# One chunk of each slot's first output projection as three fp32r products, with scales held in registers

**Profile.** One profiled execution on the slowest core, in us unless ns is written; L12 is line 12 of the kernel. 1 busy time (PEld: TensorE's weight loads), 2 busy tenths in 40 slices (PEclk: granted clock), 3 DMA queues, 4 the chain that ended last, 5 costly groups with the idle time before them and its releaser, 6 DMA issues.

```text
span 1227.1 us, 14141 instructions
## 1 busy us (share of the span) xinstructions
PE 1208.0 (98%) x4401; PEld 767.8 (63%) x4401; DVE 1030.4 (84%) x1033; ACT 1093.0 (89%) x1225; POOL 481.5 (39%) x300
## 2 busy tenths in 40 slices
PE   8889999999999999999999999999999999999998
PEld 2767666666666666666666666666666666666665
DVE  3698989888988988988898898898889889888850
ACT  4489999999999999999999999999999999999973
POOL 0002444344434434434443443444344344344345
PEclk9899999999999999999999999999999999999999
DMA  8840000000000000000000000000000000000000
GB/s 316 298 128 25 1 9 9 0 8 8 0 8 8 0 8 8 8 0 8 8 0 8 8 0 8 8 8 0 8 8 0 8 8 8 0 8 9 1 9 16
DMA packets 8891, 30.06 MB, mean 24 GB/s; under 512 B 1128, under 2 KB 5032, under 8 KB 6952
## 3 DMA queue, kind: packets, MB, share of 16 engines
q1 hardware_dynamic: 8872, 29.82, 6.7%
HBM read 23.42 MB, written 6.39 MB: 24 GB/s over the span
## 4 chain that ended last, share of the span: by engine, by line
PE 93%; DVE 4%; issue 1%; DMA 1%; ACT 1%; SPq 0%; POOL 0%; DVEq 0%; ACTq 0%
PE acc L498 27%; PE acc L442 26%; PE hid L470 7%; PE hid L472 7%; PE hid L471 7%; PE hid L430 7%; PE hid L431 7%; PE acc L364 1%; PE hid L340 1%; DVE work L742 1%; DVE work L730 1%; DVE work L760 1%; PE hid L348 1%; DMA work<-kT 0%; PE hid L325 0%
## 5 line engine op out<-in xcount | busy, mean ns | idle before, releaser
L802 POOL TENSOR_TENSOR work<-work 128x960 f32<-128x960 f32 x208 | 371.4, 1786 | 528.7 <-DVE work L760 516.0
L442 PE MATMUL acc<-work,wout_sb 128*128 128x480 f32 x832 | 371.8, 569 | 3.1 <-DVE work L760 3.1
L498 PE MATMUL acc<-work,wout_sb 128*128 128x480 f32 x832 | 368.3, 565 | 0.7 <-DVE bias L755 0.7
L730 DVE TENSOR_TENSOR work<-work,hid 128x960 f32<-128x960 f32 x208 | 240.0, 1154 | 86.4 <-ACT work L575 83.9
L760 DVE SCALAR_TENSOR_TENSOR work<-work,coef 128x960 f32<-128x960 f32 x208 | 252.4, 1214 | 34.0 <-ACT work L597 34.0
L742 DVE SCALAR_TENSOR_TENSOR work<-work,coef_den 128x960 f32<-128x960 f32 x208 | 264.1, 1270 | 0.0
L735 DVE SCALAR_TENSOR_TENSOR work<-work,coef,hid 128x960 f32<-128x960 f32 x208 | 252.5, 1214 | 6.5
L589 ACT ACTIVATE work<-work,c_den,coef_den 128x960 f32<-128x960 f32 x208 | 248.6, 1195 | 2.0 <-DVE work L742 2.0
L594 ACT ACTIVATE work<-hid 128x960 f32<-128x960 f32 x208 | 203.4, 978 | 50.2 <-PE hid L472 50.2
L575 ACT ACTIVATE work<-hid,coef 128x960 f32<-128x960 f32 x208 | 240.7, 1157 | 0.0
L470 PE MATMUL hid<-x_hi,win_hi 128*128 128x480 f32 x416 | 237.5, 571 | 0.0
(11 more groups left out here) (92 smaller groups left out, 618.3 us busy)
## 6 DMA issues: line engine op xcount, KB each, us to landing
outT<-y_out SPq DMA_DIRECT2D x26, 240.0 KB, 2.0
work<-v SPq DMA_DIRECT2D x6, 1024.0 KB, 7.1
work<-qT SPq DMA_DIRECT2D x12, 480.0 KB, 3.5
work<-kT SPq DMA_DIRECT2D x5, 1024.0 KB, 7.4
w_in_sb<-w_in SPq DMA_DIRECT2D x2, 1024.0 KB, 12.9
wout_sb<-w_out SPq DMA_DIRECT2D x2, 1024.0 KB, 6.7
work<-kT SPq DMA_DIRECT2D x2, 256.0 KB, 3.5
work<-kT SPq DMA_DIRECT2D x1, 512.0 KB, 6.1
```

The lines of the kernel that those rows point to most:

```text
L442: mm = nc.tensor.matmul(acc1[:, 0:TILE], wout1_sb[:, 2 * po + c, :], ubuf[:, (j - LAG_OUT1) % U_BUFS, c, :], start=(po == 0 and c == 0), s ...
L498: mm = nc.tensor.matmul(acc2[:, 0:TILE], wout2_sb[:, 2 * po + c, :], rbuf[:, (j - LAG_OUT2) % R_BUFS, c, :], start=(po == 0 and c == 0), s ...
L730: nc.vector.tensor_tensor(u, u, h, ALU.mult).then_inc(v_ready, 1)
L802: nc.gpsimd.tensor_tensor(r, r, r, ALU.mult).then_inc(sq_ready, 1)
```

**Starting point.**

| stretch of the span | PE busy | DVE busy | ACT busy | POOL busy | granted clock of PE |
|---|---|---|---|---|---|
| whole span, 1227.1 us | 98% | 84% | 89% | 39% | 0.994 |
| 600 to 700 us (steady part) | 100.00 us | 87.20 us | 93.11 us | 41.35 us | 1.00 |
| 100 to 150 us (first tiles) | 49.34 us | 48.23 us | 48.44 us | 13.77 us | 0.97 |

**Reference program.**

```python
# 1. attention through 49 agents
agent_v = softmax(scale * agents @ k.T) @ v
x = softmax(scale * q @ agents.T) @ agent_v
# 2. first layer, 2048 hidden units: a quotient of polynomials
h = x @ w_in
P = a[0] + a[1]*h + a[2]*h**2 + a[3]*h**3
Q = 1 + abs(b[0])*abs(h) + abs(b[1])*h**2
x = (P / (Q + 1e-6)) @ w_out
# 3. second layer, 2048 hidden units
r = maximum(x @ w_in2, 0)
out = (s * r*r + b) @ w_out2
```

**Change tried.** The second chunk of each slot's first output projection is no longer one float32 product. Its activations g are rounded to fp32r (`g_hi`, on ScalarE in even slots and on VectorE in odd ones), GpSimd makes the rest (`g_lo`) after its square, and TensorE adds hi\*hi, lo\*hi and hi\*lo, with weights split once at the start. The first output projection lies four slots behind in place of three. ScalarE's scales a3 and b1 come from registers, and the constant bias of L589 is given as a number.

```diff
-LAG_OUT1 = 3
+LAG_OUT1 = 4
+LAG_SPLIT = 2
...
+G_BUFS = 4
+W1_SPLIT_SLOT = 2
...
+        def as_register(eng, name, column):
+            reg = eng.alloc_register(name)
+            eng.reg_load(reg, column[0:1, :].bitcast(I32))
+            return reg
...
 # TensorE
                 if runs(first, LAG_OUT1):
...
-                    for c in range(2):
-                        mm = nc.tensor.matmul(acc1[:, 0:TILE], wout1_sb[:, 2 * po + c, :], ubuf[:, (j - LAG_OUT1) % U_BUFS, c, :],
-                                              start=(po == 0 and c == 0), stop=(po == PAIRS - 1 and c == 1))
-                    mm.then_inc(out1_done, 1)
+                    x = acc1[:, 0:TILE]
+                    nc.tensor.matmul(x, wout1_sb[:, 2 * po, :], ubuf[:, (j - LAG_OUT1) % U_BUFS, 0, :], start=(po == 0), stop=False)
+                    pe.wait_ge(ghi_even if j % 2 == LAG_OUT1 % 2 else ghi_odd, half_count(tile, j, LAG_OUT1))
+                    nc.tensor.matmul(x, wout1_hi[:, po, :], g_hi[:, gb, :], start=False, stop=False)
+                    nc.tensor.matmul(x, wout1_lo[:, po, :], g_hi[:, gb, :], start=False, stop=False)
+                    pe.wait_ge(glo_ready, at(1 - LAG_OUT1))
+                    nc.tensor.matmul(x, wout1_hi[:, po, :], g_lo[:, gb, :], start=False, stop=(po == PAIRS - 1)).then_inc(out1_done, 1)
 # ScalarE
                     nc.scalar.activation(ubuf[:, j % U_BUFS], hid1[:, j % 2, :, 0:TILE], ACT.Identity,
-                                         scale=A3, bias=A2).then_inc(u_ready, 1)
+                                         scale=a3, bias=A2).then_inc(u_ready, 1)
+                if runs(first, LAG_SPLIT) and j % 2 == LAG_SPLIT % 2:
+                    act.wait_ge(g_ready, at(1 - LAG_SPLIT))
...
+                    nc.scalar.activation(g_hi[:, (j - LAG_SPLIT) % G_BUFS, :], ubuf[:, (j - LAG_SPLIT) % U_BUFS, 1, :],
+                                         ACT.Copy).then_inc(ghi_even, 1)
                 if runs(first, LAG_OUT1) and last_of_tile(j, LAG_OUT1):
...
-                    nc.scalar.activation(q, q, ACT.Ln, scale=B1_SAFE, bias=c_den[:, 0:1]).then_inc(ln_ready, 1)
+                    nc.scalar.activation(q, q, ACT.Ln, scale=b1_safe, bias=DEN_BIAS).then_inc(ln_ready, 1)
...
+                if first == W1_SPLIT_SLOT:
+                    act.wait_ge(wout1_landed, 16)
+                    nc.scalar.activation(wout1_hi[:], wout1_odd, ACT.Copy).then_inc(wout1_hi_ready, 1)
 # VectorE, at the head of its slot
+                if runs(first, LAG_SPLIT) and j % 2 != LAG_SPLIT % 2:
+                    dve.wait_ge(g_ready, at(1 - LAG_SPLIT))
...
+                    nc.vector.tensor_copy(g_hi[:, (j - LAG_SPLIT) % G_BUFS, :], ubuf[:, (j - LAG_SPLIT) % U_BUFS, 1, :]).then_inc(ghi_odd, 1)
 # GpSimd, the order of a slot
                     nc.gpsimd.tensor_tensor(r, r, r, ALU.mult).then_inc(sq_ready, 1)
+                if runs(first, LAG_SPLIT):
+                    gb = (j - LAG_SPLIT) % G_BUFS
+                    pool.wait_ge(ghi_even if j % 2 == LAG_SPLIT % 2 else ghi_odd, half_count(tile, j, LAG_SPLIT))
+                    nc.gpsimd.tensor_tensor(g_lo[:, gb, :], ubuf[:, (j - LAG_SPLIT) % U_BUFS, 1, :], g_hi[:, gb, :].bitcast(F32),
+                                            ALU.subtract).then_inc(glo_ready, 1)
                 if p == Q_SUM_SLOT and next_tile:
                     q_divide(tile(0, 2))
                 if p == Q_SUM_SLOT + 1 and next_tile:
                     q_rest(tile(0, 2))
...
                 if runs(first, LAG_OUT1) and last_of_tile(j, LAG_OUT1):
                     par = (j - LAG_OUT1) % BODY // PAIRS
                     pool.wait_ge(x1_ready, tile(LAG_OUT1, 1))
                     pool.wait_ge(x1_hi_ready, tile(LAG_OUT1, 1))
                     nc.gpsimd.tensor_tensor(x1_lo[:, par, :], x1[:], x1_hi[:, par, :].bitcast(F32), ALU.subtract).then_inc(x1_lo_ready, 1)
```

More of the change, by code:

```diff
@@ L30 @@
 F32R = mybir.dt.float32r
+I32 = mybir.dt.int32
 D = 128
@@ L139, in build @@
         wout1_sb = sb("wout1_sb", [128, CHUNKS, D])
+        wout1_hi = sb("wout1_hi", [128, PAIRS, D], F32R)
+        wout1_lo = sb("wout1_lo", [128, PAIRS, D], F32R)
+        g_hi = sb("g_hi", [128, G_BUFS, TILE], F32R)
+        g_lo = sb("g_lo", [128, G_BUFS, TILE], F32R)
         wout2_sb = sb("wout2_sb", [128, CHUNKS, D])
@@ L145, in build @@
         bias2 = sb("bias2", [128, 1])
-        c_den = sb("c_den", [128, 1])
         q_first = sb("q_first", [D, TILE])
@@ L208, in build @@
         ln_ready, inv_ready, g_ready, out1_done = sem("ln_ready"), sem("inv_ready"), sem("g_ready"), sem("out1_done")
+        ghi_even, ghi_odd, glo_ready = sem("ghi_even"), sem("ghi_odd"), sem("glo_ready")
+        wout1_hi_ready, wout1_lo_ready = sem("wout1_hi_ready"), sem("wout1_lo_ready")
         x1_ready, x1_hi_ready, x1_lo_ready = sem("x1_ready"), sem("x1_hi_ready"), sem("x1_lo_ready")
@@ L237, in step_blocks, with half_count @@
             return min(2, TILES - 1 - 2 * n) * TB
+        def as_register(eng, name, column):
+            reg = eng.alloc_register(name)
+            eng.reg_load(reg, column[0:1, :].bitcast(I32))
+            return reg
+        wout1_odd = wout1_sb[:].rearrange("p (o two) d -> p o two d", two=2)[:, :, 1, :]
+        def half_count(tile, j, lag):
+            return tile(lag, 0) * (PAIRS // 2) + (j - lag) % PAIRS // 2 + 1
         def runs(first, lag):
@@ L434, in slot @@
                     po = (j - LAG_OUT1) % PAIRS
+                    gb = (j - LAG_OUT1) % G_BUFS
                     pe.wait_ge(g_ready, at(1 - LAG_OUT1))
@@ L437, in slot @@
                         pe.wait_ge(wout1_landed, 16)
+                        pe.wait_ge(wout1_hi_ready, 1)
+                        pe.wait_ge(wout1_lo_ready, 1)
                         pe.wait_ge(aw_lo_ready, 4)
@@ L562, in _ @@
             act.wait_ge(b1_safe_ready, 1)
+            a3 = as_register(act, "a3", A3)
+            b1_safe = as_register(act, "b1_safe", B1_SAFE)
             def slot(at, at2, tile, first, j):
@@ L575, in slot @@
                     nc.scalar.activation(ubuf[:, j % U_BUFS], hid1[:, j % 2, :, 0:TILE], ACT.Identity,
-                                         scale=A3, bias=A2).then_inc(u_ready, 1)
+                                         scale=a3, bias=A2).then_inc(u_ready, 1)
+                if runs(first, LAG_SPLIT) and j % 2 == LAG_SPLIT % 2:
+                    act.wait_ge(g_ready, at(1 - LAG_SPLIT))
+                    if first >= LAG_SPLIT + G_BUFS:
+                        act.wait_ge(out1_done, at(1 - LAG_SPLIT - G_BUFS))
+                    nc.scalar.activation(g_hi[:, (j - LAG_SPLIT) % G_BUFS, :], ubuf[:, (j - LAG_SPLIT) % U_BUFS, 1, :],
+                                         ACT.Copy).then_inc(ghi_even, 1)
                 if runs(first, LAG_OUT1) and last_of_tile(j, LAG_OUT1):
@@ L723, in slot @@
                 next_tile = first // PAIRS + 1 < TILES
+                if runs(first, LAG_SPLIT) and j % 2 != LAG_SPLIT % 2:
+                    dve.wait_ge(g_ready, at(1 - LAG_SPLIT))
+                    if first >= LAG_SPLIT + G_BUFS:
+                        dve.wait_ge(out1_done, at(1 - LAG_SPLIT - G_BUFS))
+                    nc.vector.tensor_copy(g_hi[:, (j - LAG_SPLIT) % G_BUFS, :], ubuf[:, (j - LAG_SPLIT) % U_BUFS, 1, :]).then_inc(ghi_odd, 1)
                 if runs(first, 0):
@@ L768, in _ @@
             nc.gpsimd.memset(ones[:], 1.0).then_inc(consts_ready, 1)
-            nc.gpsimd.memset(c_den[:], DEN_BIAS)
             nc.gpsimd.memset(avT[:], 0.0)
@@ L806, in slot @@
                     q_rest(tile(0, 2))
+                if first == W1_SPLIT_SLOT:
+                    pool.wait_ge(wout1_hi_ready, 1)
+                    nc.gpsimd.tensor_tensor(wout1_lo[:], wout1_odd, wout1_hi[:].bitcast(F32), ALU.subtract).then_inc(wout1_lo_ready, 1)
                 if first == 7:
```

**Outcome.** The edit cost 9.1% of the run time.

The changed kernel takes 1340.17 us (median of four runs, 1339.76 to 1342.5) against 1229.2 us for the kernel before beside it: 1.0909 times as long, with a 95% interval of 1.0896 to 1.0922. That is 111 us more, or 4.6 us for each of the 24 tiles that have a division of attention weights beside them.

A forecast was written before the change was run, and what follows sets the result against it. The prediction took TensorE to bound the steady part. From 1228 us it took 33 us for shorter weight loads and added 67 us for waits on x1_lo, giving 1262 us, range 1238 to 1284 us.

The forecast's parts named there:

- The saving of TensorE: Shorter weight loads in the split projection chunk on TensorE: 0.16 us a slot, about 33 us over 208 slots.
- The stop at x1_lo: Before L470 TensorE idles for x1_lo behind GpSimd's division: 2.7 to 3.0 us per tile, 65 to 72 us in all.
- nothing gives this back: TensorE's idle time before L470, 65 to 72 us, is not recovered, as TensorE is full elsewhere.
- GpSimd beside VectorE: GpSimd's new subtraction every slot may slow L742 (1.68 against 1.27 us) and delay q_rsum; smaller term, left within the range.
- ScalarE's scales in registers: On ScalarE, may shorten L575 and L589, but ScalarE is not the bound, so nothing credited.

**Why the prediction was wrong in size and right in sign.**

The change makes the kernel slower because of two things that it puts into GpSimd's list, and neither alone explains the 111 us. First, with the output projection one slot later, x1_lo (the rest that GpSimd makes once a tile and the second layer's products need) falls into the slot in which GpSimd divides the attention weights, behind that division; TensorE, the bound, stands before the second layer's first product for 3.76 us in each of 24 tiles, 90.2 us in all. Second, GpSimd's new subtraction g_lo runs beside VectorE's denominator (two operands in SBUF) in 149 of 208 slots and lengthens it from 1270 to 1522 ns on the mean. With x1_lo moved ahead alone the kernel took 1276.98 us, with g_lo cut to 8 columns alone 1287.45 us, with both 1207.48 us, against 1229 before and 1340 after. The prediction set a stop of TensorE at x1_lo (67 us) against a saving of TensorE (33 us). The sign and the place of the stop were right; what failed is the size of the stop, the clock behind it, which had no term, and g_lo beside VectorE, which was held for small.

- **The saving of TensorE** was forecast at 0.16 us a slot and 33 us. It is there, a little smaller: 0.13 us between unhindered slots, some 27 us, and with both causes taken out the kernel is 1.7% faster than before, about 21 us.
- **The stop at x1_lo** was forecast from the order of GpSimd's list (division first, then x1_lo), for 24 tiles, and that is what happened. Its size was not: 2.7 to 3.0 us a tile were forecast from start to start, and about 3.9 us came (3.8 us of it idle time). With the lag of four alone, put into the kernel before, it is 2.2 us (1.71 us idle). There the division starts 7.4 us behind TensorE's first product of its slot, and 7.9 us in the kernel before: ScalarE and VectorE have come 0.5 us nearer to TensorE, most likely while it stands. Reading the distance off an undisturbed trace left this out, and "nothing gives this back" was wrong by that much. In the changed kernel VectorE is held up on its way to the division instead, and the distance is 9.3 us; with g_lo cut to 8 columns it is 7.9 us and the stop 2.46 us, so about 1.4 of the 3.83 us come from g_lo.
- **The clock** was no term of the sum. Behind a stop of 3.83 us TensorE ran at half clock for some microseconds and lost 1.7 us, and at all 23 stops from 166 us on it lost some 38 us in this way. The mean granted clock bears it out, 0.96 from 400 to 1000 us against 1.00 before. This is the largest piece missing from the sum: 90 + 38 - 27 = 101 of the 111 us. The Trainium skill says the same of waits on transfers in "TensorE: Matmul & The Clock Gate", section "HAM oscillation — how this bites in real kernels": where the wait between two pieces of work is long, the engine is throttled again and each piece starts at the low clock. The trace agrees behind the stops of 3.7 to 3.8 us (mean granted clock 0.50 to 0.65 in the stretch behind them). Shorter stops differ among themselves: behind those of 1.6 to 1.7 us with the lag of four alone the clock stayed at 1.00, behind those of 2.2 to 2.5 us with g_lo cut to 8 columns it fell at 10 of 23 boundaries, and behind those of 1.4 to 1.8 us with x1_lo moved ahead (TensorE waits for attention weights there) at 7 of 24. The length of a stop alone thus doesn't tell whether the clock falls.
- **GpSimd beside VectorE** was seen (1.68 us for the denominator beside x1_lo, once a tile) but left "within the range" as a small term. That step failed: g_lo comes 208 times, it takes VectorE's slack (98.04 of 100 us busy with the lag put back to three alone), and it alone makes the kernel 4% slower than before with x1_lo out of the way, 69 us more than without g_lo. The range ended at 1284 us: it left at most 22 us for this and nothing for the clock.
- **ScalarE's scales in registers** were given nothing. The two operations got 91 and 191 ns shorter (the second with its bias as a number too), on an engine that the changed kernel hardly waits for (4% of its chain of waits). No run takes them out alone. In the kernel with both causes taken out, ScalarE is busy for 571 of 600 us in the steady part; with the durations of the kernel before it would be busy, by an estimate from these rows, for nearly all of the 600, so there the scales may well be needed.

**What to carry to other kernels.**

When a step is moved by one slot, follow what hangs on its last piece through every engine's list, and look what now stands ahead of it there; the cure can be a change of order alone (here worth 63 us). A wait on the bounding engine costs more than its length where the clock falls behind it (here always behind 3.7 us and more, at some boundaries behind 1.8 to 2.5 us), so price the time at the low clock too. Before giving GpSimd more work, look in the trace for one place where that kind of work already runs beside VectorE, and multiply what it does there by how often it will now happen.

**What the runs showed of the hardware.**

VectorE's denominator, which has both tensors in SBUF, gets longer beside GpSimd's subtraction: in the changed kernel one started at 638.08 us, g_lo ended at 638.88 us, and it took 1.81 in place of 1.21 us. The 149 denominators that overlap a g_lo take 1.64 us on the mean, the 58 that overlap no work of GpSimd 1.21 us. The second Horner step (L776 in the changed kernel), which reads one of its tensors from PSUM, kept 1214 ns on the mean in every kernel, though GpSimd's square (1.89 us) runs beside it:

```profile
L776 DVE SCALAR_TENSOR_TENSOR work<-work,coef,hid 128x960 f32<-128x960 f32 x208 | 252.5, 1214 | 6.5
```

This is what the Trainium skill says in "SBUF — State Buffer", section "Who interferes with whom": a VectorE instruction with two SBUF inputs contends with a GpSimd instruction that reads SBUF, one with at most one SBUF input does not, as long as it is outside VectorE's two-port modes. It goes the other way too: the g_lo of 649.88 us, which starts inside a denominator, took 2.12 in place of 1.21 us.

A small copy suffers too: the cast of 120x196 values behind the denominator took 1.14 us on the mean in the changed kernel, where it stands beside g_lo, and 0.26 us in the kernel before.

With g_lo cut to 8 columns, the lag of three is some 8 us slower (1215.2 us) than the lag of four with x1_lo ahead (1207.48 us). That lies in the start: from the first product of slot 16 to that of slot 207 both take 1013.4 to 1013.5 us, and at slot 16 the lag of three is already 7.5 us behind. Its first output projection comes a slot earlier and waits 8.8 us, in place of 3.5 us, for GpSimd to split the weights.

What is open: why the clock falls behind some of the stops of 1.8 to 2.5 us and not behind others of the same length, and what the scales in registers are worth by themselves.
